# Attention scores moved behind the products with V, on TensorE and on ScalarE

## The edit

Within the same slot, `scores(k + 1)` moves on TensorE from the head of the slot to behind `with_v(k - 2)`. On ScalarE its eviction, `scores_out(k + 1)`, moves from behind the first job evictions to behind `outputs_out(k - 2)`, ahead of `mix_terms`. No instruction is added or taken away, and the semaphores that each one waits for stay the same.

```diff
@@ ScalarE @@
                     relu(k - 1)
                 job_evicts(k, "C")
-                if k + 1 < NSTEPS:
-                    scores_out(k + 1)
                 if 0 <= k - 2 < NSTEPS:
                     turned_out(k - 2)
                 job_evicts(k, "A1")
...
                 job_evicts(k, "A3")
                 if 0 <= k - 2 < NSTEPS:
                     outputs_out(k - 2)
+                if k + 1 < NSTEPS:
+                    scores_out(k + 1)
                 for u in MIX_AT.get(k, []):
                     mix_terms(*u)
                 job_evicts(k, "B")
@@ TensorE @@
             for k in range(NSLOTS):
-                if k + 1 < NSTEPS:
-                    scores(k + 1)
                 if 0 <= k - 2 < NSTEPS:
                     turn(k - 2)
                 job_parts(k, "A")
...
                 if 0 <= k - 2 < NSTEPS:
                     with_v(k - 2)
+                if k + 1 < NSTEPS:
+                    scores(k + 1)
                 job_parts(k, "B")
                 if k + 1 < NSTEPS:
                     idle(k, "B")
```

## The computation

```python
# attention, top 32 of 576 scores in each row; B, H, S, D = 4, 8, 576, 64
scores = (1 / np.sqrt(D)) * np.matmul(q, k.transpose(0, 1, 3, 2))
kth = np.partition(scores, -32, axis=-1)[..., -32:-31]
scores = np.where(scores >= kth, scores, -1e9)
attn = softmax(scores)                       # max subtracted, exp, divided by sum
x = np.matmul(attn, v)                       # -> [B, S, 512]
# mixing block: each row with the row before it
xk = mu_k * x + (1 - mu_k) * x_prev
xr = mu_r * x + (1 - mu_r) * x_prev
k = np.maximum(xk @ w_k, 0)                  # [B, S, 1024]
x = sigmoid(xr @ w_r) * (k * k @ w_v)
# experts: each row goes through one of 8, taken by its logits and a local gate
out[b, s] = p[e] * (np.maximum(x[b, s] @ w1[e], 0) @ w2[e])
```

## Where the time went without the edit

| what | value |
|---|---|
| time, median of 3 runs (lowest to highest) | 1203.28 us (1203.15 to 1204.09) |
| profiled execution: its own time / span of its trace | 1202.12 us / 1200.3 us |
| TensorE busy | 1112.6 us (93%) |
| VectorE busy | 758.3 us (63%) |
| ScalarE busy | 553.0 us (46%) |
| GpSimd busy | 436.7 us (36%) |
| mean granted clock of TensorE | 0.959 |

### Profiler output for the unedited kernel

How to read it: one execution, slowest core, us unless ns; L and a number is a source line. 1 busy time by engine, 2 the same in 40 slices (tenths; PEclk the granted TensorE clock), 3 DMA queues, 4 the chain that set the end, 5 groups by cost and what they waited for, 6 DMA issues and landing times.

```text
span 1200.3 us, 23810 instructions
## 1 busy us (share of the span) xinstructions
PE 1112.6 (93%) x9036; PEld 863.2 (72%) x9037; DVE 758.3 (63%) x1624; ACT 553.0 (46%) x921; POOL 436.7 (36%) x561
## 2 busy tenths in 40 slices
PE   5999999899999999999999999975799999999996
PEld 4888898788888888888898899973444444444442
DVE  6999999999999989999999795005100000000000
ACT  3656766766666666666676466220111111111111
POOL 1235555555454455455555356220211111111111
PEclk9899999999999899999999799985899999999998
DMA  6810100200010200000000000009241714411010
GB/s 139 255 37 10 36 8 13 69 19 18 20 28 13 65 5 21 15 8 8 15 1 2 14 2 8 16 24 398 61 168 48 290 35 175 173 35 35 34 35 4
DMA packets 81744, 70.96 MB, mean 59 GB/s; under 512 B 61991, under 2 KB 61991, under 8 KB 81642
## 3 DMA queue, kind: packets, MB, share of 16 engines
q1 hardware_dynamic: 77586, 58.26, 15.5%
q0 software_dynamic: 4000, 11.28, 2.8%
q10 hardware_dynamic: 56, 0.02, 0.0%
HBM read 60.08 MB, written 11.27 MB: 59 GB/s over the span
## 4 chain that ended last, share of the span: by engine, by line
PE 79%; DVE 5%; ACT 5%; SPq 4%; issue 4%; POOL 1%; DMA 1%; ACTq 0%; POOLq 0%; DVEq 0%
PE PM L1102 16%; PE SIX L1220 13%; PE PM L1236 10%; PE PM L1099 10%; PE SIX L1054 7%; PE SIX L1040 5%; PE SIX L1025 5%; PE PM L1132 5%; PE SIX L1236 2%; DVE TOP L842 2%; DVE BIG L851 2%; PE SIX L1230 2%; SPq L432 1%; PE PM L1117 1%; SPq L431 1%
## 5 line engine op out<-in xcount | busy, mean ns | idle before, releaser
L842 DVE MAX8 TOP<-BIG 128x8 f32<-128x576 f32 x576 | 405.5, 744 | 21.0 <-ACT BIG L660 20.8
L851 DVE MATCH_REPLACE8 BIG<-TOP,BIG 128x576 f32<-128x576 f32 x432 | 316.7, 739 | 0.0
L515 POOL TENSOR_TENSOR P<-BIG,P 128x576 f32<-128x576 f32 x144 | 202.8, 1432 | 83.8 <-ACT P L649 83.4
L1102 PE MATMUL PM<-XM,WMIX 128*128 128x128 f32 (+3 forms) x1632 | 217.5, 290 | 8.0 <-POOL XM L550 4.2
L1102 PEld LDWEIGHTS PM<-XM,WMIX 128*128 128x128 f32 x1632 | 204.7, 195 | 11.4 <-issue 4.3
L973 DVE TENSOR_SCALAR WMIX<-SIX 128x512 f32<-128x512 f32 x22 | 15.2, 691 | 270.5 <-PE SIX L1220 270.5
L1220 PE MATMUL SIX<-BIG,WMIX 128*128 x352 | 160.3, 598 | 5.5 <-ACT WMIX L779 4.7
L1099 PE MATMUL PM<-KSQ,WMIX 128*128 128x128 f32 (+3 forms) x1088 | 143.8, 288 | 0.1
L1099 PEld LDWEIGHTS PM<-KSQ,WMIX 128*128 128x128 f32 x1088 | 136.2, 194 | 1.4 <-ACT XROW L726 0.2
L1236 PE MATMUL PM<-BIG,WMIX 128*128 x288 | 129.5, 592 | 0.0
L1220 PEld LDWEIGHTS SIX<-BIG,WMIX 128*128 128x128 f32 x352 | 65.4, 192 | 78.9 <-issue 78.9
(11 more groups left out here) (127 smaller groups left out, 1052.1 us busy)
## 6 DMA issues: line engine op xcount, KB each, us to landing
BIG<-in_moe_w SPq DMA_DIRECT2D x16, 2048.0 KB, 13.2
x_rows<-XROW SPq DMA_DIRECT2D x24, 192.0 KB, 2.0
BIG<-in_k SPq DMA_DIRECT2D x32, 128.0 KB, 2.4
BIG<-in_q SPq DMA_DIRECT2D x32, 128.0 KB, 2.5
BIG<-in_v SPq DMA_DIRECT2D x32, 128.0 KB, 2.4
WMIX<-in_moe_w_k SPq DMA_DIRECT2D x1, 2048.0 KB, 8.5
WMIX<-in_moe_w_v SPq DMA_DIRECT2D x1, 2048.0 KB, 15.3
WMIX<-in_moe_w_r SPq DMA_DIRECT2D x1, 1024.0 KB, 10.6
```

The source lines that it names most:

```text
L515: nc.gpsimd.tensor_tensor(P[n % 2][:, t, :], SC[n % 3][:, t, :], P[n % 2][:, t, :], ALU.subtract).then_inc(sub_done, 1)
L842: nc.vector.max(TOP[:, n % 2, t, 8 * r:8 * r + 8], src[:, t, :]).then_inc(top, 1)
L851: nc.vector.match_replace(WK[:, t, :], TOP[:, n % 2, t, 8 * r:8 * r + 8], src[:, t, :], NEG).then_inc(top, 1)
L1102: last = nc.tensor.matmul(o, (wk if kind == "k" else wr)[:, c, f * 128:(f + 1) * 128], XM[:, at % 2, "kr".index(kind), c, 0:n], start=(c = ...
```

## Timing with the edit

Run time went up by 3.1%.

The changed kernel takes 1240.22 us (median of 4 runs, 1236.11 to 1244.45): 1.0308 times the time before, 95% interval 1.0269 to 1.0347, so some 37 us slower. The four runs lie in two pairs, near 1236 and near 1244 us, and the trace is of an execution of 1236.11 us, so that its span, 1234.3 us against 1200.3 us before, shows 34.0 us of the difference.

What follows compares the result with a forecast made beforehand. It took VectorE's selection of each row's 32 largest scores, from 40 to about 740 us, as the bound, with TensorE nearly as full. The sum was 1203.3 + 7.7 = 1211 us, range 1194 to 1228 us.

Steps and rivals of the forecast that it cites:

- Where VectorE meets the scores: At the third MAX8 of VectorE's row: scores' eviction, 4.3 us early before, would end 0.6 us late; largest lead left about 2 us.
- the term of 7.7 us: VectorE's added idling during selection: half of 15.7 us, which is 5.2 in 120 us spread over 360 us.
- an easing on ScalarE: ScalarE becomes free earlier for evictions that TensorE's first batch of a step waits for; reason for taking half of 15.7 us.
- The rival, 1194 us by ScalarE's earlier evictions: ScalarE no longer waits for scores; TensorE's waits for it and VectorE's 8.9 us go: 1194 us; chance of faster 0.27.
- Tail and experts keep their lengths: After the selection, the tail and the experts should take as long as before, adding nothing to the 7.7 us.

## Looking back

### Why the prediction was right in direction and wrong in size

**Main cause.** The scores' eviction lost its lead over VectorE, which is the busiest engine beside TensorE while the rows' largest scores are selected. VectorE's waits for that eviction rose from 20.8 to 66.1 us. With the same new order but scores made one step further ahead, VectorE waited only for the first scores, and the kernel took 1207.22 us, 1.0023 times the time before (0.999 to 1.0056), instead of 1.0308 times.

**Where VectorE meets the scores: right.** The prediction worked out, from one step, that an eviction 4.3 us early would come about when it is wanted, with at most about 2 us left. In the changed kernel's step at 229.51 us the eviction ended at 230.64 us and VectorE took it up about 231.8 us: 1.1 us of lead in a step without trouble. Over all steps of that trace no lead is longer than 2.6 us. With only ScalarE's eviction moved back and TensorE's order as before, about half of the loss was there (1222.33 us, 1.0154 times).

**The size: wrong.** The failed step is the term of 7.7 us, the price of the lost lead. It took the idle share that VectorE had in a late stretch, 5.2 of 120 us from 400 to 520 us, spread it over the 360 us that were nearly without idling, which gave 15.7 us, and took half of that for an easing on ScalarE (half is 7.85, not 7.7; nothing hangs on it). Three things were wrong in that term or missing from it:

- The rate was taken where it is low. From 400 to 520 us the changed kernel idles 4.9 of 120 us, no more than before, since the kernel before had next to no lead to lose there: in its step at 412 us the eviction ended at 413.34 us and VectorE took it up with the third MAX8 of its row, about 413.7 us, 0.3 us later, against 4.3 us at 211 us. From 40 to 400 us, where there was a lead, VectorE idles 6.3 + 7.3 + 13.3 = 26.9 us in the changed kernel, against 0.7 us before; that is 26.2 us where the prediction had 7.7. One wait alone, which ends at 334.40 us, is 8.67 us long.
- The easing did not come; ScalarE waits for VectorE instead. Its `relu` waits for VectorE and stands ahead of evictions that TensorE needs; this wait grew from 5.0 to 45.7 us, and TensorE's waits for ScalarE from 25.2 to 43.8 us, instead of falling as the halving assumed. The Trainium skill, "TensorE: Matmul & The Clock Gate", section "Architectural detail: the array is 16× 32×32, not 1× 128×128", says that ScalarE's queue is strictly first in, first out. The trace agrees: the job eviction at 234.91 us came behind `relu` and the eviction of the weights. So a delay of VectorE can come back to it, as in the step from 230 to 245 us; how much of the loss goes this way isn't shown.
- Behind such stalls TensorE's clock fell to half, and the products with V and the scores that VectorE waits for were then made slowly. From 40 to 740 us the mean granted clock went from 0.98 to 0.94. With fillers in the stalls it was 0.98 again and the loss 1.74 instead of 3.08 per cent; how much of this difference is the clock and how much the stall itself stays open. The 1.74 per cent that are left, about 21 us (the kernel took 1225.62 us), are still nearly three times the forecast.

The lines of the first point are the step of the kernel before at 412 us and two windows of the trace after (length, busy us of PE, PEld, DVE, ACT, POOL, granted clock):

```profile
412.21 1.13 ACT L660 ACTIVATE BIG<-SIX 128x1152 f32<-128x1152 f32 x1 [1.81 <-PE SIX L1025]
412.29 2.06 DVE L842 MAX8 TOP<-BIG 128x8 f32<-128x576 f32 x3
```

```profile
40.00:160.00 120.00, 105.90 (x1169) 96.62 (x1167) 113.67 (x247) 71.56 (x115) 47.91 (x56) 0.94 0.22 53
...
280.00:400.00 120.00, 112.55 (x1156) 103.31 (x1156) 106.69 (x232) 74.15 (x127) 55.73 (x74) 0.91 0.09 21
```

Also outside the sum: the first 40 us, with no lead yet, cost VectorE 1.45 + 3.67 = 5.1 us in its second and third steps, where before it waited for the first scores only.

Not all of VectorE's 66.1 - 20.8 = 45.3 us of added waits reach the end. Its last MAX8 starts 39.6 us later (774.7 against 735.1 us), and the last products with V 33.6 us later: they began 30.8 us behind that MAX8 before, and begin 24.8 us behind it now.

**The rival, 1194 us by ScalarE's earlier evictions: wrong.** ScalarE stopped standing in front of them for scores, but then stood there for VectorE.

**Tail and experts keep their lengths: right.** The last products with V came 33.6 us later and the span grew by 34.0 us.

A remedy for the coupling through `relu` failed: with `relu` moved behind the evictions that TensorE needs, ScalarE waited 90.2 us for GpSimd ahead of the exponents, VectorE waited longer for the scores (59.1 us from 40 to 760 us, against 49.1 us), and the kernel took 1248.94 us.

### What to carry to other kernels

Before moving a producer later in an in-order slot, read its lead: the time from the end of its output to the moment the busiest engine takes it up. Read it in several steps, since it can change along a kernel (here from 4.3 us at 211 us to 0.3 us at 412 us). If the move uses that lead up, make the producer run one step further ahead in exchange, if the buffers allow it; here this brought back all that could be measured. And price a lost lead by the longest steps of the stretch that has the lead, and by what they set off on the other engines, not by the mean idle share of another stretch: VectorE idled 13.3 of 120 us in one stretch of the changed kernel and 4.9 in the next.

### What the runs showed of the hardware

A stall of 2.29 us of TensorE on another engine's eviction was followed by a granted clock of 0.51 from 236 to 243 us, the lower of its two levels (1.2 of 2.4 GHz) for nearly all of that time, though TensorE was busy throughout those 7 us; 40 products with V then took 2.44 us instead of 1.39 us. The Trainium skill, "TensorE: Matmul & The Clock Gate", section "HAM oscillation — how this bites in real kernels", describes a loop that waits between tiles and starts each tile at half clock; the trace agrees in that the work behind a wait runs at half clock, though the wait here is for another engine's eviction, where the page has a longer one for a transfer. For TensorE the stall so cost about twice: 2.29 us as the wait, and (2.44 - 1.39) + (2.50 - 1.35) = 2.2 us in the slow products with V and scores behind it.
